# Two first loads as plain transfers on two queues, and three constants in one transfer

**Profiler page.** One profiled execution on the slowest core, in us unless ns is written; L12 is line 12 of the kernel. 1 busy time (PEld: TensorE's weight loads), 2 busy tenths in 40 slices (PEclk: granted clock), 3 DMA queues, 4 the chain that ended last, 5 costly groups with the idle time before them and its releaser, 6 DMA issues.

```text
span 1061.2 us, 12640 instructions
## 1 busy us (share of the span) xinstructions
PE 1022.1 (96%) x4976; PEld 861.5 (81%) x4976; DVE 493.1 (46%) x789; ACT 391.5 (37%) x726; POOL 463.0 (44%) x437
## 2 busy tenths in 40 slices
PE   1799999999999999999999999999999999999998
PEld 0688888888988888888888888888888888888887
DVE  2899999999422222222222222222275334243342
ACT  1688888888320311203022030210225225052240
POOL 0578888886110153351623416234115417054250
PEclk9999999999999999999999999999999999999999
DMA  2854544440230101111011110111100201101002
GB/s 57 226 129 120 132 112 108 120 119 8 116 123 1 40 1 40 40 40 40 1 40 40 40 40 3 38 40 40 40 5 35 80 1 40 40 1 40 1 20 99
DMA packets 27856, 59.91 MB, mean 56 GB/s; under 512 B 3734, under 2 KB 5910, under 8 KB 27670
## 3 DMA queue, kind: packets, MB, share of 16 engines
q1 hardware_dynamic: 27798, 59.11, 18.9%
HBM read 38.24 MB, written 3.17 MB: 39 GB/s over the span
## 4 chain that ended last, share of the span: by engine, by line
PE 75%; DVE 18%; DMA 4%; ACT 1%; POOL 1%; issue 1%; SPq 1%; DVEq 0%
PE psum L448 74%; DVE probsT_lo L585 7%; DVE row_negmax L624 6%; DMA proj_raw<-in_proj 2%; DVE qm_ops L575 1%; DVE attn_raw L667 1%; DMA k_ops<-kq_raw 1%; DVE row_inverse L636 1%; DMA kq_raw<-in_qT 1%; PE psum L439 1%; DVE row_weight L608 1%; POOL kq_raw L848 0%; ACT probs L775 0%; PE psum L429 0%; DVE row_inverse L644 0%
## 5 line engine op out<-in xcount | busy, mean ns | idle before, releaser
L448 PE MATMUL psum<-x_hi,w_hi 128*128 128x512 f32 (+1 forms) x592 | 227.0, 384 | 0.0
L448 PE MATMUL psum<-x_hi,w_lo 128*128 128x512 f32 (+1 forms) x592 | 226.9, 383 | 0.0
L448 PE MATMUL psum<-x_lo,w_hi 128*128 128x512 f32 (+1 forms) x592 | 226.9, 383 | 0.0
L858 POOL TENSOR_TENSOR w_lo<-w_raw,w_hi 128x512 fp32r<-128x512 f32 x96 | 123.1, 1288 | 221.7 <-ACT w_hi L755 221.7
L759 ACT ACTIVATE h_hi<-psum 128x512 fp32r<-128x512 f32 (+1 forms) x100 | 57.8, 581 | 396.8 <-PE psum L448 396.8
L674 DVE SCALAR_TENSOR_TENSOR h_lo<-psum,h_hi 128x512 fp32r<-128x512 f32 (+1 forms) x92 | 62.6, 680 | 187.5 <-ACT h_hi L759 187.5
L448 PE MATMUL psum<-h_hi,w_hi 128*128 128x512 f32 x384 | 149.4, 389 | 0.0
L448 PE MATMUL psum<-h_lo,w_hi 128*128 128x512 f32 x384 | 149.4, 389 | 0.0
L448 PE MATMUL psum<-h_hi,w_lo 128*128 128x512 f32 x384 | 149.4, 389 | 0.0
L917 POOL TENSOR_TENSOR acc<-acc,tmp 128x512 f32<-128x512 f32 x72 | 93.2, 1294 | 119.2 <-DVE tmp L707 119.2
L448 PEld LDWEIGHTS psum<-x_hi,w_lo 128*128 128x128 f32 x592 | 111.2, 188 | 21.9
(11 more groups left out here) (74 smaller groups left out, 1477.1 us busy)
## 6 DMA issues: line engine op xcount, KB each, us to landing
w_raw<-in_w SPq DMA_DIRECT2D x16, 1024.0 KB, 5.1
w_raw<-in_w_in SPq DMA_DIRECT2D x4, 1024.0 KB, 5.0
w_raw<-in_w_out SPq DMA_DIRECT2D x4, 1024.0 KB, 5.2
v_raw<-in_v SPq DMA_DIRECT2D x16, 192.0 KB, 2.6
gate<-gate_dram SPq DMA_DIRECT2D x1, 3072.0 KB, 10.5
out<-acc SPq DMA_DIRECT2D x12, 256.0 KB, 2.0
kq_raw<-in_kT SPq DMA_DIRECT2D x15, 192.0 KB, 3.2
kq_raw<-in_qT SPq DMA_DIRECT2D x15, 192.0 KB, 3.4
```

Source lines behind the costliest of these rows:

```text
L448: made = engine.matmul(bank_of(group)[:, 0:width], stationary, moving, start=t == 0 and n == 0, stop=t == MT - 1 and n == 2)
L858: engine.tensor_tensor(lo, raw, hi.bitcast(F32), ALU.subtract).then_inc(w_low, 1)
```

**Starting point.**

- time, median of 3 runs: 1063.19 us (1062.24 to 1063.81)
- profiled execution, its own time: 1062.97 us
- its span: 1061.2 us
- PE busy: 1022.1 us (96%)
- DVE / ACT / POOL busy: 493.1 / 391.5 / 463.0 us
- first slice of 40 (26.5 us), PE: 1 tenth busy
- other slices, PE: 7 to 9 tenths busy

**Reference program.**

```python
def _attn_ref(q, k, v, proj):
    q_bits = (np.einsum('bhsd,dk->bhsk', q, proj) > 0).astype(np.int64)
    k_bits = (np.einsum('bhsd,dk->bhsk', k, proj) > 0).astype(np.int64)
    ...
    mask = q_bucket[:, :, :, None] == k_bucket[:, :, None, :]
    scores = scale * np.matmul(q, k.transpose(0, 1, 3, 2))
    scores = np.where(mask, scores, -1000000000.0)
    attn = np.exp(scores - np.max(scores, axis=-1, keepdims=True))
    attn = attn / (np.sum(attn, axis=-1, keepdims=True) + 1e-09)
    return np.matmul(attn, v)

def _moe_ref(x, domain_probs, w1, w2):
    p = domain_probs / (domain_probs.sum(-1, keepdims=True) + 1e-09)
    for e in range(E):
        h = np.maximum(x @ w1[e], 0.0)
        out += p[:, e:e + 1] * (h @ w2[e])
    return out

def _moe2_ref(x, w_in, w_out):
    h = x @ w_in
    g = np.where(h >= 1, h, np.where(h <= -1, 0.0, (h + 1) ** 2 / 4))
    return g @ w_out
```

**Modification.** Keys and queries of head 0 are each loaded by two plain transfers, one for partitions 0 to 63 and one for 64 to 127, in place of one transfer with a broadcast source. The keys stay on SyncE's queue, and the queries are issued on ScalarE's. The identity, the flips and the projection (written out twice on the host, one copy for each half of the partitions) become the columns of one input of 128 x 135 numbers, and one transfer loads it behind the keys. Who waits for one of the three now waits for that transfer.

```diff
-        ident = sb("ident", [P, P])
-        flips = sb("flips", [P, 1])
+        given = sb("given", [P, P + 1 + BITS])
+        ident, flips, proj_raw = given[:, 0:P], given[:, P:P + 1], given[:, P + 1:P + 1 + BITS]
...
-        proj_loaded, flips_loaded = semaphore("proj_loaded"), semaphore("flips_loaded")
-        identity_loaded, p_loaded = semaphore("identity_loaded"), semaphore("p_loaded")
+        given_loaded, p_loaded = semaphore("given_loaded"), semaphore("p_loaded")
...
-            engine.dma_start(first_raw[:, 1, :], kT[0].partition_broadcast(2)).then_inc(first_k_loaded, 16)
-            engine.dma_start(first_raw[:, 0, :], qT[0].partition_broadcast(2)).then_inc(first_q_loaded, 16)
-            engine.dma_start(proj_raw[:], proj.partition_broadcast(2)).then_inc(proj_loaded, 16)
-            engine.dma_start(flips[:], flip).then_inc(flips_loaded, 16)
+            for rows in (TOP, BOTTOM):
+                engine.dma_start(first_raw[rows, 1, :], kT[0]).then_inc(first_k_loaded, 16)
+            engine.dma_start(given[:], constants).then_inc(given_loaded, 16)
...
                 if step == -5:
-                    engine.dma_start(ident[:], identity).then_inc(identity_loaded, 16)
                     engine.dma_start(p_raw[:], domain_probs.rearrange("(p t) e -> p t e", t=TT)).then_inc(p_loaded, 16)
...
-                e.wait_ge(identity_loaded, 16)
+                e.wait_ge(given_loaded, 16)
...
-                e.wait_ge(first_k_loaded, 16)
+                e.wait_ge(first_k_loaded, 32)
                 engine.tensor_scalar(km_part, raw_k, SCALE, None, ALU.mult).then_inc(first_k_high, 1)
...
-                        raw = proj_raw[:].unsqueeze(1).to_broadcast([P, 2, BITS])
-                        e.wait_ge(proj_loaded, 16)
+                        raw = proj_raw.unsqueeze(1).to_broadcast([P, 2, BITS])
+                        e.wait_ge(given_loaded, 16)
                         e.wait_ge(constants_set, 1)
                         engine.tensor_copy(hi, raw).then_inc(proj_split, 1)
...
-                e.wait_ge(flips_loaded, 16)
+                e.wait_ge(given_loaded, 16)
...
         @block.scalar
         def _(engine):
             e = Engine(engine)
+            for rows in (TOP, BOTTOM):
+                engine.dma_start(first_raw[rows, 0, :], qT[0]).then_inc(first_q_loaded, 16)
             for half in range(2):
                 cols = columns(half)
                 raw_q, raw_k = first_raw[:, 0, cols], first_raw[:, 1, cols]
-                e.wait_ge(first_k_loaded, 16)
+                e.wait_ge(first_k_loaded, 32)
                 engine.activation(k_ops[BOTTOM, 0, cols], raw_k[BOTTOM], ACT.Copy, scale=SCALE).then_inc(first_k_bottom, 1)
-                e.wait_ge(first_q_loaded, 16)
+                e.wait_ge(first_q_loaded, 32)
...
-        "proj": np.ascontiguousarray(proj),
...
-        "identity": np.eye(P, dtype=np.float32),
-        "flip": flip,
+        "constants": np.concatenate([np.eye(P, dtype=np.float32), flip, np.concatenate([proj, proj])], axis=1),
```

More of the change, by code:

```diff
@@ L26, in wait_ge, with build @@
             self.reached[semaphore.name] = value
-def build(nc, qT, kT, v, proj, domain_probs, w1, w2, w_in, w_out, identity, flip, gate_dram, out):
+def build(nc, qT, kT, v, domain_probs, w1, w2, w_in, w_out, constants, gate_dram, out):
     HEADS, D, S = qT.shape
@@ L34, in build @@
     FFN_F = w_in.shape[1]
-    BITS = proj.shape[1]
+    BITS = constants.shape[1] - P - 1
     KT = S // P
@@ L89, in build @@
         attn_raw = sb("attn_raw", [P, S])
-        proj_raw = sb("proj_raw", [P, BITS])
         proj_ops = sb("proj_ops", [P, 4, PC], F32R)
@@ L428, in turn @@
                     i, kt = divmod(TURN * u + n, KT)
-                    made = engine.transpose(ps[:, P * n:P * n + P], probs[:, i % PROBS, P * kt:P * kt + P], ident[:])
+                    made = engine.transpose(ps[:, P * n:P * n + P], probs[:, i % PROBS, P * kt:P * kt + P], ident)
                 made.then_inc(turned, 1)
```

**Predicted.** The prediction took the opening to be bound by its first loads, two broadcasts moved one after the other. 1063.2 - 14.3 for earlier landing + 0.9 given back = 1049.8 us; it predicted 1050.0 us, between 1047.3 and 1053.2.

**Outcome.** The edit saved 1.2% of the run time.

The changed kernel takes 1050.2 us (median of 4 runs, 1049.12 to 1051.73); the kernel before, run again beside it, takes 1063.5 us (1062.24 to 1065.08). The ratio is 0.9878, 95% interval 0.9865 to 0.989 (not the bare quotient of the two medians, which is 0.9875): 13.3 us faster. So the two spans differ by only 11.3 us, and part of what follows looks for the other 2 us.

A forecast was written before the change was run, and what follows sets the result against it.

The forecast's parts named there:

- The landing: Kernel opening: all of head 0's keys and queries and the constants land at about 6.2 us in place of 20.5.
- The part given back at the start: Before the first score: ScalarE's 0.52 us and VectorE's 0.36 us no longer hide behind the queries' flight, about 0.9 us lost.
- The rest is a plain shift: From the queries' work through the first score to the end: order unchanged, later loads hang on this chain, everything moves earlier.
- The sum: Whole kernel: 1063.2 - 14.3 (earlier landing) + 0.9 (given back) = 1049.8 us.
- The way to end slower: Late loads on ScalarE's queue crowd the second head's, attention order worsens, 1066 us; slower by over 0.2% had chance 0.015.

**Why the prediction was right.**

The forecast was 1050.0 us (1047.3 to 1053.2), faster with a chance of 0.96; measured were 1050.2 us against 1063.5, ratio 0.9878 (0.9865 to 0.989).

- **The main cause is the form of the two first loads.** The prediction said that a broadcast is moved by a couple of the 16 DMA engines, one broadcast after the other. The source of each load was a broadcast of two copies, and such a transfer kept about two of the 16 DMA engines busy at about 50 GB/s, so 384 KB of keys and 384 KB of queries, one after the other, were in at about 20 us. With the four plain transfers alone, on the same single queue and with the constants still separate, the kernel took 1050.01 us, ratio 0.9863 (0.9846 to 0.9879): the whole gain. The prediction read this from digits of one tenth in the DMA view and 9 us for each load. The Trainium skill, "DMA: Bandwidth & Descriptors", in its section "Why a DMA increments its semaphore by 16 and not by 1", says that a transfer uses the largest number of engines up to 16 that divides the slowest dimension of both of its patterns, and on SyncE's and ScalarE's queues the lowest-numbered ones. By that rule a leading dimension of two means two engines, the same two for either queue; the traces agree, with a DMA share of 0.13 of 16 while both broadcasts ran on two queues. That the two are the lowest-numbered ones, and that the leading dimension of two is the reason and not the broadcast as such, no run here separates.
- **The landing was forecast well.** The prediction had all of the first head's data and the constants land at about 6.2 us. Keys were first used at 6.10 us, queries at 6.64, the projection at 6.96. The second head's loads were issued at 2.58 and 3.09 us, and forecast for about 3.
- **The part given back at the start was slightly too large, and its sum was not the right one.** Forecast were 0.9 us, as ScalarE's 0.52 and VectorE's 0.36 us of work on the keys, which no longer hides behind the queries' flight. These two run side by side (both engines start on the keys at 6.10 us), so they do not add. From 20.48 to 6.10 us are 14.38 us, and the first score moved from 27.20 to 13.49, by 13.71 us: 0.67 us given back. Of these, 0.54 us are ScalarE's work on the keys (it starts on the queries at 6.64 us), and nearly all the rest is GpSimd's part of the queries, 1.83 us in place of 1.70. With an identical opening, but later weight loads, the kernel before had its first score at 26.98 us in place of 27.20, so 0.2 us of such a difference can be chance.
- **"The rest is a plain shift" missed.** In the profiled pair the lead fell from 13.71 us at the first score to 11.3 us at the end. The move of head 3 (of 0 to 15) out of the raw buffer ran while a 1 MB weight load was in flight and took 7.87 us in place of 6.19, the next head's data came late, ScalarE waited 3.80 us for it in place of 1.26, and TensorE stood idle for 2.6 us. Only about 0.3 us of the lead went after that, although the granted clock of TensorE fell to 0.50, its lower level of 1.2 GHz. With the weight loads issued one head later in both kernels the lead stayed at about 13.5 us until the loads came, and the plain shift held that far; then the kernel before lost more than the changed one, and the spans differ by 14.2 us and the medians by 14.0 (1048.06 against 1062.05 us).
- **So the total agrees partly by chance.** The sum had 13.4 us, and the medians differ by 13.3. The weight loads, which the prediction left out, cost both kernels: with them issued one head later the changed kernel is 2.1 us faster and the kernel before 1.5 us, by medians. Only the difference of the two, 0.6 us, bears on what the change brings, and it is no larger than the scatter of the runs. In the profiled pair the loss is 2.4 us, but the profiled execution of the changed kernel is the slowest of its four. How often and how strongly the others lose there was not seen.
- **The other two parts of the change carry nothing that can be measured.** Merged constants with the broadcasts kept gave a ratio of 1.0002 (0.9991 to 1.0013); two queues with merged constants and the broadcasts kept gave 1.0001 (0.9991 to 1.001); plain transfers and merged constants on one queue gave 1050.44 us against 1050.2 with two queues. The first score even came earliest, at 13.10 us, where the constants stayed separate and all loads were on one queue. The prediction gave no separate shares to them. The Trainium skill, same page, section "Issuing engines are not separate DMA queues", says that issuing on several engines saves only the time of issuing; the first score at 13.49 us with two queues and 13.61 with one agrees.
- **The way to end slower did not occur.** In it the loads on ScalarE's queue start late, the first score stays near 27 us and the kernel takes 1066 us; the first score was at 13.49.

**What to carry to other kernels.**

Where the DMA view shows one tenth while the kernel waits for a load, look at the form of the transfer, a broadcast source above all, before adding queues: here two plain copies of 192 KB replaced one broadcast of 384 KB and took 13 us off the start. A long issue of a tiny transfer (6.16 us here) can be a symptom of what stands ahead of it. When a start moves, follow one event per head down the trace and see where the lead shrinks: here a prefetch of weights beside a chain of small moves held that chain up, and issuing it one head later made the changed kernel 2.1 us faster (1048.06 us) and the kernel before 1.5 us (1062.05).

**What the runs showed of the hardware that was not expected.**

- Two broadcasts on two queues do not add up: together 50 GB/s, and the keys came at 19.72 us in place of 11.53 us with one queue.
- With plain transfers a second queue delays the first data: keys at 6.10 us with two queues, at 4.71 us with one, presumably since the queries' transfers run at the same time; this was not tested by itself.
- Three kernels start early with the weight loads unmoved: the changed one, the one with plain transfers on one queue and merged constants, and the one with plain transfers and separate constants. In them the move of head 3 takes 7.87, 7.84 and 7.78 us. In the three that start late, the kernel before and the two with broadcasts and merged constants (on one queue and on two), it takes 6.19, 6.00 and 6.43 us. In all six the move begins 6.9 to 7.5 us after the issue of the second weight load. In the changed kernel the slower of the two weight loads landed after 13.6 us, in the kernel before after 9.5 us. It is not the early start as such: with the weight loads one head later the move beside them takes 5.86 us in the changed kernel and 6.57 in the kernel before, the other way round. What decides it was not found.
- The three profiled executions of those early kernels were each the slowest of their four runs (1051.73, 1051.24 and 1050.98 us), and that of the changed kernel with later weight loads was not (1047.99 us, median 1048.06).
